# Two heads' scores by one product against zero-padded keys, with three loads under way

## The edit

The keys of a pair get a buffer for each head, in which the other head's 64 partitions are zero. One product over all 128 partitions then gives the scores of both heads, side by side in PSUM; the local mask is laid out twice as wide, and the layout of maxima, sums and scores follows. The key buffers go from four to three, and each key load is split by head. Up to three loads are under way where there were two; the values and weights are loaded in another order; the shares (`probs`) come laid out by partition and are loaded last of the attention's loads. Every engine's order in the attention changes.

```diff
-    QK_BUFS = 4
+    QK_BUFS = 3
-        k_buf = at("k_buf", [P, QK_BUFS, STRIDE + S], at_h + QK_BUFS * S * 4)
+        k_buf = at("k_buf", [P, QK_BUFS, 2, STRIDE + S], at_h + QK_BUFS * S * 4)
-        mask_local = at("mask_local", [P, LOCAL_GROUPS, KW], at_masks + 2 * P * 4, F32R)
+        mask_local = at("mask_local", [P, LOCAL_GROUPS * 2, KW], at_masks + 2 * P * 4, F32R)
...
-                    sp.dma_start(kT[:, at, STRIDE:STRIDE + S], kt[b, pair, :, :]).then_inc(s_k_in[at], 16)
+                    for h in range(2):
+                        d = slice(h * DH, (h + 1) * DH)
+                        sp.dma_start(kT[d, at, h, STRIDE:STRIDE + S], kt[b, pair, d, :]).then_inc(s_k_in[at], 16)
...
-                sp.dma_start(p_raw[:, :, :], probs.rearrange("(t p) e -> p t e", p=P)).then_inc(s_p_in, 16)
+                sp.dma_start(p_raw[:, :, :], probs[:, :, :]).then_inc(s_p_in, 16)
...
             load_qk(0)
             load_qk(1)
+            load_qk(2)
             landed_qk(0)
-            load_qk(2)
+            load_a(0, (0, 1))
             landed_qk(1)
-            load_a(0, (0, 1))
+            load_v(0)
             landed_qk(2)
-            load_v(0)
             load_a(0, (2, 3))
+            load_qk(3)
             landed_v(0)
-            load_qk(3)
+            load_v(1)
             landed_a(4)
-            load_v(1)
+            load_v(2)
             landed_qk(3)
             load_qk(4)
             landed_v(1)
-            load_v(2)
-            landed_qk(4)
             load_qk(5)
             landed_v(2)
             load_v(3)
-            load_shares()
+            landed_qk(4)
+            load_qk(6)
             landed_qk(5)
-            load_qk(6)
+            load_qk(7)
             landed_v(3)
             load_v(4)
             landed_qk(6)
-            load_qk(7)
+            load_v(7)
+            landed_qk(7)
+            load_v(5)
...
+            for buf in range(QK_BUFS):                       # VectorE, at the start
+                for h in range(2):
+                    d, other = slice(h * DH, (h + 1) * DH), slice((1 - h) * DH, (2 - h) * DH)
+                    nc.vector.memset(kT[other, buf, h, :], 0.0).then_inc(s_edge, 1)
+                    nc.vector.memset(kT[d, buf, h, 0:STRIDE], 0.0).then_inc(s_edge, 1)
...
                 for half, i, q0, qw in blocks_of(n):         # TensorE, scores(n)
                     group, p0 = place(n, half, i)
                     k0, kw = (q0, KW) if local else (STRIDE + q0, qw)
-                    col = group * KW + keys_of(n).start
-                    for h in range(2):
-
-                        d = slice(h * DH, (h + 1) * DH)
-                        ins = nc.tensor.matmul(ps[p0:p0 + qw, banks[h], col:col + kw], qT[d, buf, q0:q0 + qw],
-                                               kT[d, buf, k0:k0 + kw], start=False, stop=True,
-                                               skip_group_check=True)
+                    dst = scores_of(n)[p0:p0 + qw, 2 * group:2 * group + 2, 0:kw]
+                    ins = nc.tensor.matmul(dst, qT[:, buf, q0:q0 + qw], kT[:, buf, :, k0:k0 + kw],
+                                           start=False, stop=True, skip_group_check=True)
...
             scores(0)                                        # TensorE's order
             scores(1)
-            scores(2)
-            prob_transposes(0, 0, idle=8)
+            scores(2, idle=5)
+            prob_transposes(0, 0, idle=5)
             prob_transposes(0, 1)
             prob_transposes(1, 0)
+            outputs(0)
             prob_transposes(1, 1)
-            outputs(0)
             scores(3)
             outputs(1)
-            scores(4)
             prob_transposes(2, 0)
             prob_transposes(2, 1)
+            scores(4)
             scores(5)
+            outputs(2)
             prob_transposes(3, 0)
             prob_transposes(3, 1)
-            outputs(2)
             scores(6)
             outputs(3)
             prob_transposes(4, 0)
             prob_transposes(4, 1)
+            scores(7)
             product(0, M1, [0])
-            scores(7)
+            outputs(4)
             prob_transposes(5, 0)
             prob_transposes(5, 1)
-            outputs(4)
             product(0, M1, [1])
```

More of the change, by code:

```diff
@@ L35, in attention_then_mlps @@
     N, D = B * S, PAIRS * P
-    EXPERTS = probs.shape[1]
+    EXPERTS = probs.shape[2]
     SCALE = 1.0 / DH ** 0.5
@@ L152, in attention_then_mlps @@
         at_raw_prob = at_more + (KW + P) * 4
-        raw_prob = at("raw_prob", [P, PROBS, 2, GROUPS, KW + 1], at_raw_prob)
+        raw_prob = at("raw_prob", [P, PROBS, GROUPS * 2, KW + 1], at_raw_prob)
         prob = at("prob", [P, 2, 2, GROUPS * KW], at_prob)
@@ L170, in attention_then_mlps @@
         warm = little("warm", [P, 1])
-        smax = little("smax", [P, 2, 2, GROUPS])
-        ssum = little("ssum", [P, 2, 2, GROUPS])
-        srec = little("srec", [P, 2, 2, GROUPS])
+        smax = little("smax", [P, 2, GROUPS * 2])
+        ssum = little("ssum", [P, 2, GROUPS * 2])
+        srec = little("srec", [P, 2, GROUPS * 2])
         qT = q_buf
@@ L263, in keys_of @@
             return slice(0, KW) if is_local(n) else slice(KW - SW, KW)
+        BY_GROUP = 2 * KW
+        BANK_GROUPS = 512 // BY_GROUP
         def scores_of(n):
-            g = groups(n)
-            return ps[:, score_banks(n), 0:g * KW].rearrange("p h (g k) -> p h g k", g=g)[:, :, :, keys_of(n)]
+            flat = ps[:, score_banks(n), :].rearrange("p b n -> p (b n)")[:, 0:groups(n) * BY_GROUP]
+            return flat.rearrange("p (g k) -> p g k", k=KW)[:, :, keys_of(n)]
         def probs_of(n):
-            return raw_prob[:, n % PROBS, :, 0:groups(n), keys_of(n)]
+            return raw_prob[:, n % PROBS, 0:2 * groups(n), keys_of(n)]
         def half_span(n, half):
@@ L456, in _ @@
             landed_qk(6)
-            load_qk(7)
+            load_v(7)
+            landed_qk(7)
+            load_v(5)
             landed_v(4)
-            load_v(5)
-            landed_qk(7)
+            load_b(0, (0,))
+            landed_v(7)
             load_v(6)
             landed_v(5)
[L463 to L466, removed]
             load_b(0, (1,))
+            load_shares()
             for s in range(1, SUBS):
@@ L507, in _ @@
             done(nc.gpsimd.affine_select(out=band, in_=band.bitcast(F32), compare_op=ALU.is_ge,
[L508 removed]
+                                         fill=MASKED / SCALE, base=-1, pattern=[[0, LOCAL_GROUPS * 2], [1, KW]],
                                          channel_multiplier=-1))
             done(nc.gpsimd.affine_select(out=band, in_=band.bitcast(F32), compare_op=ALU.is_ge,
[L511 removed]
+                                         fill=MASKED / SCALE, base=STRIDE, pattern=[[0, LOCAL_GROUPS * 2], [-1, KW]],
                                          channel_multiplier=1))
[L514 removed]
+            done(nc.gpsimd.memset(mask_local[QW:2 * QW, 0:2, 0:STRIDE].bitcast(F32), MASKED / SCALE))
             done(nc.gpsimd.memset(ident[:, :], 0.0))
@@ L585, in normalised @@
                 p_ap, g = probs_of(n), groups(n)
+                p_ap = p_ap.rearrange("p (g h) k -> p h g k", h=2)
+                by_head = srec[:, n % 2, 0:2 * g].rearrange("p (g h) -> p h g", h=2)
                 nc.gpsimd.tensor_tensor(
                     prob[:, n % 2, :, 0:g * KW].rearrange("p h (g k) -> p h g k", g=g)[:, :, :, keys_of(n)], p_ap,
-                    srec[:, n % 2, :, 0:g].unsqueeze(3).to_broadcast(p_ap.shape),
-                    ALU.mult).then_inc(s_prob, 1)
+                    by_head.unsqueeze(3).to_broadcast(p_ap.shape), ALU.mult).then_inc(s_prob, 1)
             normalised(0)
             normalised(1)
+            normalised(2)
             wa_low(0, A11)
             wa_low(0, A12)
+            normalised(3)
             wa_low(0, S2)
-            normalised(2)
-            normalised(3)
             x_low(0, B11)
+            normalised(4)
             wa_low(0, S3)
             wa_low(0, A22)
-            normalised(4)
             normalised(5)
-            wa_low(0, S1)
             normalised(6)
@@ L607, in _ @@
             normalised(7)
+            wa_low(0, S1)
             x_low(0, T3)
@@ L610, in _ @@
             x_low(0, T1)
+            x_low(0, B22)
             wa_low(0, S4)
-            x_low(0, B22)
             wb_low(0, 0)
@@ L732, in h_high @@
                         nc.scalar.activation(dst, src, ACT.Relu).then_inc(s_h_hi, 1)
-            nc.scalar.dma_start(kT[:, 0, STRIDE:STRIDE + S], kt[0, 0, :, :]).then_inc(s_k_in[0], 16)
+            for h in range(2):
+                d = slice(h * DH, (h + 1) * DH)
+                nc.scalar.dma_start(kT[d, 0, h, STRIDE:STRIDE + S], kt[0, 0, d, :]).then_inc(s_k_in[0], 16)
             act.wait_ge(s_warm, 1)
@@ L741, in _ @@
             pT_copy(0, 1)
+            wa_high(0, A11)
             exps(2)
+            att_out(0)
             pT_copy(1, 0)
-            wa_high(0, A11)
```

(105 more changed lines are left out.)

10 lines of the change are left out of this document (4 added, 6 removed).

## The computation

```python
batch, n_heads, seq, head_dim = (2, 8, 576, 64)       # q and k are normal draws * 0.8, v * 0.1
scores = q @ k.transpose(0, 1, 3, 2) / sqrt(D)
rel = pos[:, None] - pos[None, :]
mask_local = (rel >= 0) & (rel < 32)                  # heads 0 to 3
mask_strided = (rel >= 0) & (pos[None, :] % 32 == pos[:, None] % 32)   # heads 4 to 7
attn = softmax(where(mask, scores, -1e9)); x = attn @ v    # x becomes [1152, 512]
x = relu(x @ moe_w_in) ** 2 @ moe_w_out               # d_ff 2048
p = domain_probs / (domain_probs.sum(-1, keepdims=True) + 1e-09)       # [1152, 4]
out = sum over e of p[:, e:e + 1] * (relu(x @ w1[e]) @ w2[e])          # 4 experts, d_ff 1024
```

## Where the time went without the edit

| what | value |
| --- | --- |
| three runs | 620.05, 616.74, 617.38 us (median 617.38) |
| the profiled execution | 618.16 us, its span 616.4 us, mean granted clock 0.992 |
| TensorE busy | 606.4 us, 98% of the span |
| VectorE, ScalarE, GpSimd busy | 365.1, 222.0, 278.2 us |
| TensorE's waits in 0 to 60 us | 7.2 us, 1.1 of them before its first operation |
| packets under 512 bytes | 2928 |
| VectorE's memset of 64 x 512 | 485 ns |

### One profiled run, no edit

One profiled execution on the slowest core, in us unless ns is written; L12 is line 12 of the kernel. 1 busy time (PEld: TensorE's weight loads), 2 busy tenths in 40 slices (PEclk: granted clock), 3 DMA queues, 4 the chain that ended last, 5 costly groups with the idle time before them and its releaser, 6 DMA issues.

```text
span 616.4 us, 11939 instructions
## 1 busy us (share of the span) xinstructions
PE 606.4 (98%) x4668; PEld 564.5 (92%) x4668; DVE 365.1 (59%) x802; ACT 222.0 (36%) x508; POOL 278.2 (45%) x229
## 2 busy tenths in 40 slices
PE   8889999999999999999999999999999999999998
PEld 6779999999999999989989989989989989989987
DVE  5677496856757687836536536446446446456452
ACT  2568463632533545521322332332322232232210
POOL 4657963560461378863452452353353353350300
PEclk8799999999999999999999999999999999999999
DMA  7873110220120220120220120130030030010012
GB/s 233 241 228 100 44 40 31 69 69 2 69 69 2 70 69 1 65 73 1 64 74 0 62 76 1 30 108 1 24 113 1 7 125 8 1 70 0 1 52 102
DMA packets 16807, 36.96 MB, mean 60 GB/s; under 512 B 2928, under 2 KB 3440, under 8 KB 16752
## 3 DMA queue, kind: packets, MB, share of 16 engines
q1 hardware_dynamic: 16608, 35.91, 17.6%
q10 hardware_dynamic: 144, 0.29, 0.1%
HBM read 33.84 MB, written 2.36 MB: 59 GB/s over the span
## 4 chain that ended last, share of the span: by engine, by line
PE 93%; DMA 5%; SPq 0%; issue 0%; DVE 0%
PE ps L1345 31%; PE ps L1347 31%; PE ps L1346 31%; DMA k_buf<-in_k 5%; DMA v_end<-in_v_last 1%; PE ps L1333 1%; PE ps L1301 0%; SPq L385 0%; PE ps L1287 0%; DVE y L1084 0%; SPq L394 0%; SPq L384 0%; SPq L420 0%
## 5 line engine op out<-in xcount | busy, mean ns | idle before, releaser
L1345 PE MATMUL ps<-xf_hi,wa_hi 128*128 128x288 f32 x672 | 199.3, 297 | 0.2 <-DVE raw_prob L877 0.2
L1347 PE MATMUL ps<-xf_hi,wa_lo 128*128 128x288 f32 x672 | 197.6, 294 | 0.8 <-issue 0.8
L1346 PE MATMUL ps<-xf_lo,wa_hi 128*128 128x288 f32 x672 | 198.3, 295 | 0.0
L541 POOL TENSOR_TENSOR wb_lo<-raw_b,wb_hi 128x512 fp32r<-128x512 f32 x48 | 61.0, 1306 | 179.7 <-ACT wb_hi L692 179.7
L1345 PEld LDWEIGHTS ps<-xf_hi,wa_hi 128*128 128x128 f32 x672 | 125.9, 187 | 1.3 <-issue 0.4
L1346 PEld LDWEIGHTS ps<-xf_lo,wa_hi 128*128 128x128 f32 x672 | 126.1, 188 | 0.5
L1347 PEld LDWEIGHTS ps<-xf_hi,wa_lo 128*128 128x128 f32 x672 | 126.5, 188 | 0.0
L1347 PE MATMUL ps<-wb_hi,h_lo 128*128 128x512 f32 (+1 forms) x292 | 113.0, 387 | 0.0
L1346 PE MATMUL ps<-wb_lo,h_hi 128*128 128x512 f32 (+1 forms) x292 | 113.0, 387 | 0.0
L1345 PE MATMUL ps<-wb_hi,h_hi 128*128 128x512 f32 (+1 forms) x292 | 112.8, 386 | 0.0
L1084 DVE SCALAR_TENSOR_TENSOR y<-ps,p_norm,y 128x512 f32<-128x512 f32 (+1 forms) x64 | 47.5, 742 | 102.3 <-PE ps L1347 102.3
(11 more groups left out here) (90 smaller groups left out, 778.8 us busy)
## 6 DMA issues: line engine op xcount, KB each, us to landing
raw_a<-in_wa SPq DMA_DIRECT2D x48, 256.0 KB, 3.5
raw_b<-in_wb SPq DMA_DIRECT2D x24, 512.0 KB, 4.2
q_buf<-in_q SPq DMA_DIRECT2D x8, 288.0 KB, 4.0
v_loc<-in_v_near SPq DMA_DIRECT2D x4, 512.0 KB, 3.8
result<-y SPq DMA_DIRECT2D x8, 256.0 KB, 2.0
k_buf<-in_k SPq DMA_DIRECT2D x7, 288.0 KB, 4.2
v_str<-in_v_far SPq DMA_DIRECT2D x4, 384.0 KB, 4.1
k_buf<-in_k ACTq DMA_DIRECT2D x1, 288.0 KB, 4.2
```

The lines of the kernel that those rows point to most:

```text
L541: nc.gpsimd.tensor_tensor(wb_lo[:, :, cols], raw_b[:, :, cols], wb_hi[:, :, cols].bitcast(F32), ALU.subtract).then_inc(s_wb_lo, 1)
L1345: nc.tensor.matmul(dst, a_hi, b_hi, start=first, stop=False)
L1346: nc.tensor.matmul(dst, a_hi, b_lo, start=False, stop=False)
L1347: return nc.tensor.matmul(dst, a_lo, b_hi, start=False, stop=last)
```

## Measured

The kernel now needs 0.77% less time.

| kernel | median | ratio to before | mean granted clock of its runs |
| --- | --- | --- | --- |
| before | 618.98 us (11 runs, 615.98 to 620.69) | 1 | 0.992 in the profiled one |
| changed | 614.23 us (11 runs, 612.33 to 615.25) | 0.9923, 95% interval 0.9908 to 0.9938 | 0.9995 |

The change makes the kernel 4.75 us faster, and the interval leaves out 1. The profiled span falls from 616.4 to 613.5 us (clock 0.992 to 0.997). TensorE's waits in 0 to 60 us fall from 7.2 to 5.8 us, and 11939 instructions become 11498. That of the changed kernel was the slowest of its eleven runs (615.25 us), that of the kernel before was faster than its median (618.16 us), so the views show less of a gap than the medians do.

What follows compares the result with a forecast made beforehand. The prediction took the loads to pace the attention until the last keys at 37.09 us; 5 us won less 1.5 us for scores is 3.5 us gained, so 613.8 us, with a range of 609.5 to 618.5.

Steps and rivals of the forecast that it cites:

- 5 us won by earlier loads: In the attention, until 51 us: of some 9.5 us to be won at most on TensorE, 5 were counted on.
- 1.5 us for dearer scores: Score products: half as many, twice the columns, all 128 rows, between the same and double cost; 1.5 us more in all.
- only an earlier end of the attention pays: From 51 us on TensorE computes almost without a gap at clock 1.00, so only ending the attention earlier can pay.
- The last pair's keys were to land at 29 to 34 us: Load chain of the attention: last keys at 29 to 34 us in place of 37.09, 3 to 8 us earlier.
- The rate was to rise with three under way: Loads up to the last keys: between the old 224 GB/s and the 275 GB/s of the best stretch.
- 4.5 of 9.5 us off for the other engines: TensorE until 51 us: dependent steps on VectorE, ScalarE and GpSimd leave 5 of some 9.5 us to be won.
- the other side, scores at double: Score products lose the two row halves: 7 us more, only 3 us of earlier loads kept, about 621 us; no own chance.
- The zeroing, as forecast: Three key buffers: about six memsets of half a microsecond ahead of the first maximum, mostly hidden behind the first loads.
- the outcome that was given 15% (slower): Whole kernel: slower by over 0.5%, chance 0.15.
- 3.4 us as lost to the granted clock: TensorE in 20 to 30 us: granted clock 0.56 and 0.76 costs about 3.4 us of 9.65 busy.

## Afterwards

### Why the prediction was right, and where it was lucky

**The size.** Forecast were 3.5 us gained and 613.8 us; measured are 4.75 us and 614.23, on another median of the kernel before (618.98 in place of 617.38). The direction and the range held. That the sum came so near is in part luck. It was 5 us won by earlier loads less 1.5 us for dearer scores. With the narrow products kept, everything else in the change gains 3.8 us (615.95 us, ratio 0.9938) and not 5; with the wide product added it is 4.75 (0.9923), so the dearer scores took nothing off that clears the noise. And the forecast put no price on splitting the key loads, which by itself costs 5.9 us.

**Where the gain can lie.** The claim was that TensorE works almost without a gap from 51 us on, so only an earlier end of the attention pays. The traces show it to a tenth of a microsecond: from the outputs of the last of the eight pairs to the end every one of fourteen kernels takes 566.7 or 566.8 us, and the change brings these outputs from 49.6 to 46.8 us in the profiled runs. That is 2.8 of the 4.75 us; the profiled execution of the changed kernel was its slowest, 1.0 us over its median.

**The main cause.** The gain comes from the new loads: with three under way and in their new order they no longer pace the attention. The chain is made of transfers until 24.8 us in the changed kernel and until 37.1 before. With only the old loads put back the kernel takes 624.95 us, 10.6 us more; every other part put back leaves it at 615.3 to 616.0 us. Where the narrow products are kept, so that the keys aren't split, the loads and the shares together still make the difference between 619.79 us (the new orders alone) and 615.95. But the loads need a partner. By themselves they gain 1.2 us (618.12, ratio 0.9981); with the new orders of the engines 3.8 us (0.9938), and with the wide product in place of the new orders 3.6 us (615.66, 0.9941), both with the shares in their new layout. Without the new loads, the orders gain nothing (1.0007) and the wide product costs 4.1 us (1.0066). Why two such different partners do the same, and how much is the number of loads under way and how much their order, no run separates.

**The loads, as forecast and not.** The last pair's keys were to land at 29 to 34 us. They were started at 27.0 to 28.1 us and had landed by 33.9, and nothing waited for them: that held. The rate was to rise with three under way: in the first 28 us it went from 236 to 255 GB/s, and to 284 where the keys weren't split (the new loads alone). But the step that turned earlier loads into 5 us was wrong in naming loads alone. In the kernel before TensorE waited only 0.6 us for keys; with the new loads alone its waits for ScalarE and VectorE stay (2.1 and 1.7 us), those for the issue grow from 1.5 to 3.1 us, and 1.2 us is all that comes out. The prediction had taken 4.5 of 9.5 us off for the other engines, which was too little for the loads by themselves.

**The scores.** They were to cost 1.5 us more. On the array they cost 1.29 - 1.02 = 0.27 us for each of four local pairs and 1.26 - 0.77 = 0.49 for each of four strided ones, 3.0 us in all: as array time this term was half its size (the other side, scores at double, had 7 us). The Trainium skill, "TensorEngine Tiling (Array Packing)", Key Properties, says that tiles of the array work independently; the rows agree as far as they go, since the wide product gives up the two row halves and is dearer. Even so, putting the narrow products back did not gain: 615.95 us against 614.23, ratios 0.9938 and 0.9923 with overlapping intervals. In its trace TensorE waited 3.7 us for its issue, and its clock was lower (0.994 against 0.9995). Why more and narrower products go with such waits isn't settled: kernels with narrow products had 1.0 to 3.7 us of them, while of those with wide ones the changed kernel and five more had none. The zeroing, as forecast, stayed nearly hidden: VectorE was through with it at 6.7 us, and TensorE waited until 6.8 for the first keys.

**What was missed.** The key loads are split by head, and the prediction gave that no price. Splitting them in the kernel before, and nothing else, costs 5.9 us (625.90, ratio 1.0095) and takes the rate in the first 37 us from 242 to 188 GB/s; the whole wide product with its padding, the split included, costs 4.1 us alone (1.0066). The new loads with three under way have 244 GB/s in the same stretch and so hide the split. The Trainium skill, "DMA: Bandwidth & Descriptors", Rules for kernel authors, advises one transfer of 128 partitions over two to the halves, as they share the same engines; this case agrees and puts a number on it. So the outcome that was given 15% (slower) was near: the changed kernel with the old loads, two under way, takes 5.8 us more than the kernel before. The split alone costs as much, so this isn't the way foreseen, by scores at double cost.

**The clock.** The prediction took 3.4 us as lost to the granted clock of 0.56 and 0.76 in 20 to 30 us, and missed the dip to 0.57 in 10 to 14. The mean of a run rose from 0.992 to 0.9995, and 0.75% of 617 us is 4.6 us, as much as the gain. Yet that the clock is the cause isn't shown, and several runs speak against it. Without its ten fillers the changed kernel has a clock of 0.995 and the same time (614.48 us), as the slow stretch fell where TensorE would have waited for keys. With waits put ahead of each score product it had a clock of 1.000 and took 623.27 us. The kernel before with 13 more fillers kept its 0.990 and took 1.7 us more, so what a full clock would bring there stays untested. In the traces the falls came behind waits: in the kernel before of 1.71 us for VectorE and 1.00 us for ScalarE, in the changed kernel of 2.33 us for keys. The Trainium skill, "TensorE: Matmul & The Clock Gate", HAM oscillation, describes matmuls that start slow after each wait for a DMA. The changed kernel agrees in part: the local pair's products right behind the 2.33 us wait still took 1.29 us, and those of the next pair, two microseconds behind it, took 2.36.

**Left open.** The intervals don't separate the shares' new layout (0.09%), the new orders in the presence of the other parts (0.18%) or the last pair of loads exchanged (pair 4's keys ahead of pair 2's values: 0.9919 against 0.9923) from nothing. The new loads with one partner but the shares in their old layout weren't tried, nor were narrow products with fillers placed for them.

### What to carry to other kernels

Look for one row behind which nothing changes, and compare executions by when they reach it. A change in the loads, one in the order of work and one in the shape of an operation may each be worth little, or cost, and pay only together, so put parts back from the changed kernel as well as adding them to the one before. When an operation's new layout splits a transfer, price the transfer too: here the same split was dear with two loads under way and not felt with three. A low clock need not cost: here it cost nothing where the engine would have waited anyway.

### What the runs showed that was not expected

- Two transfers of 64 partitions and 144 KB in place of one of 128 partitions and 288 KB, each followed by a wait for both: 188 in place of 242 GB/s, with 1.1 us or more in place of 0.43 on the queue to start them, and a half no sooner landed than the whole had been (4.1 and 4.2 us).
- Waits on a semaphore long reached, four calls ahead of each of 18 products, took the 18 from 1.31 to 4.11 us.
- Ten fillers more or less, and a mean clock of 0.9995 or 0.995, made no difference to the time (614.23 and 614.48 us).
- The wide product costs 4.1 us with the old loads, while with the new ones it takes the place of the engines' new orders: 615.66 us with it and the old orders, 615.95 without it and with the new ones.
